# Two full tiles of the first layer run ahead of its tails, right behind the v stage

## The chip, the cores and the metric

The kernel runs on one core of one Trainium2 chip. The metric is the device time of one execution in microseconds; lower is better. A run is timed three times for the kernel before, and one further execution of it is profiled.

## What is computed

An attention over channels feeds two mixture-of-experts layers, the second with one more gate.

```python
# attention: q, k, v are (2, 5056, 256)
qn = q / (norm(q, axis=1) + 1e-6);  kn = k / (norm(k, axis=1) + 1e-6)
a = softmax(kn.transpose(0, 2, 1) @ qn / tau)            # 256 x 256 for each batch
x = (v @ a).reshape(10112, 256)
# layer 1: 8 experts, w1 (8, 256, 1024), w2 (8, 1024, 256)
logits = normalize(x) @ normalize(expert_emb).T / tau
e = argmax(logits);  gate = softmax(logits)[e]
x = gate * (relu(x @ w1[e]) @ w2[e])
# layer 2: as layer 1, with logits = x @ w_gate, and the output times sigmoid(x @ w_output_gate)[e]
```

With the inputs used here nearly all rows go to two of the eight experts (about 5,100 and 4,900 rows), and a handful to each of the others.

## The kernel before

**Attention and v stage.** q and k are multiplied first. Then the v stage makes x in 40 units of 256 rows, 20 for each batch, five units to a group. For a unit `u` TensorE transposes v two units ahead (`transpose_v(u + 2)`, L1426), multiplies the high and low halves of v and of the attention matrix (L1452) into banks 0 to 2, VectorE copies the result to SBUF (`take_x`, L1062), and ScalarE squares it (L784). While a group's units run, the group before is routed: `route` on VectorE in five parts (L1077 to L1122), the exponentials on ScalarE (`exps`, L793), the rank inside each expert by two small matmuls on TensorE (`rank`, L1433). Part 4 ends in `pos_ready`, the row positions of the group. The last group is routed behind the last unit.

**Scatter.** GpSimd writes each group's ten slots of 128 rows to `xbuf[0]` in DRAM by ten indirect transfers (`scatter_rows`, L640): each expert has a region of its own there, filled in order. Nothing else is on GpSimd's queue in this stage.

**Plan.** When all positions are there, TensorE counts the rows of each expert (`count`, L1468), and VectorE's `make_plan` (L1157 to L1193) turns the counts into the number of full tiles of 256 rows of each expert, the address and presence of a rest of up to 128 rows (its tail), and, behind `plan_ready`, the order of the experts by size (`order_ready`). On `plan_ready` SyncE and ScalarE write zero rows behind each region (`pad_region`, L441).

**Tails, then full tiles.** In each layer eight tails come first, in four pairs (`TP = 4`), with weights in float32 loaded to five slots (`TAIL_SLOT`; slot 3 is `raw[:, 0]`, slot 4 `raw[:, 1]`). SyncE loads the rows of a pair (`load_tails`, L520) after all scatters have landed and the pads of the pair are written. Then the full tiles run expert by expert in a loop over registers (`each_tile`): w1 and w2 are split into a high and a low half, and each product is three matmuls (L1595 for w1, L1608 for w2). ScalarE takes relu into `h_hi` (L917), VectorE the rest into `h_lo` (L1341). In the first layer the output `y` of tile n is routed for the second layer while tile n + 1 runs (`transpose_y` L1487, `y_logits` L1494, `y_route_1`, `y_rank` L1500, `y_route_2`), and GpSimd's `dispatch` copies it to `y_out` and scatters it to `xbuf[1]`.

**Order on the queues.** Each engine runs its program in the order written. SyncE's holds, in this stage: the loads of q and k, the v groups with the weights of three tail experts between them (`n == 2`, `n == 5`, and behind the last), pads, the tails' rows, more weights, the rows of the full tiles.

Of the kernel before, what the change touches and what calls it, by code (L numbers as in the profile page):

```python
# [23 lines left out]
I32 = mybir.dt.int32  # L24
# [7 lines left out]
def build(nc, q, k, v, tau, emb, moe_tau, w1_a, w2_a, w_gate, w_ogate, w1_b, w2_b, out):  # L32
# [26 lines left out]
    TSLOTS = 5  # L59
    TAIL_SLOT = ((3, 4, 0, 1, 2, 0, 1, 2), (0, 1, 2, 3, 4, 0, 1, 2))  # L60
# [5 lines left out]
    with ExitStack() as ctx:  # L66
# [97 lines left out]
        spare += [t[:, :, :].rearrange("p d t -> p (d t)") for t in (xT_hi, xT_lo)]  # L164
# [37 lines left out]
        PAD_ROW, TAIL_ROW, TILES, EXPERT, TAIL, BIG_PAIRS = 0, 1, 2, 3, 4, 5  # L202
        plan = [sb(f"plan_{m}", [P, 6, E], I32) for m in range(2)]
# [33 lines left out]
        base_ps = ps[:, 3, 0:E]  # L237
# [69 lines left out]
        tail_w2_in = [sem(f"tail_w2_in{i}") for i in range(TSLOTS)]  # L307
        order_ready = sem("order_ready")
# [8 lines left out]
        for m in range(2):  # L317
# [10 lines left out]
            L.tail_tags = sem(f"tail_tags_{m}")  # L328
            L.tail_h_done = sem(f"tail_h_done_{m}")
            L.tail_h_ready = sem(f"tail_h_ready_{m}")  # L330
            L.tail_half_done = sem(f"tail_half_done_{m}")
# [79 lines left out]
        def each_tile(eng, m, before_expert, body, tile, big, next_weights=None, last_body=None):  # L411

            ahead, behind = next_weights or (None, None)
            eng.reg_mov(tile, TP + 1)
            if m == 0:
                eng.reg_mov(big, 1)
# [27 lines left out]
        def _(sp):  # L444
# [36 lines left out]
            for n in range(B * NG):  # L481
                b, g = divmod(n, NG)
                if n == 2:
# [12 lines left out]
            load_tail_w2(sp, 0, 2)  # L496

            tile, big = sp.alloc_register("sp_tile"), sp.alloc_register("sp_big")
            for m, L in enumerate(layers):
# [11 lines left out]
                else:  # L511
                    n_end = sp.snap(tile)
                    hold(sp, layers[0].y_scattered, n_end * 16 * SUB)
                    hold(sp, layers[0].xT_ready, n_end + 1)
                def load_tails(n):
                    if n > 2:
                        sp.wait_ge(L.xT_ready, n - 1)
                    sp.wait_ge(padded[n - 1], 16 * SUB * (m + 1))
                    for i, row in enumerate(first_rows if n == 1 else tail_rows(n)):
                        sp.dma_start(x_of(n)[:, i, :], xbuf[m][bass.ds(row, P), :]).then_inc(L.x_in_even if n % 2 == 0 else L.x_in, 16)  # L520

                def w1_used(e):
                    sp.wait_ge(L.tail_h_done, 2 * (e + 1))

                def w2_used(e):
                    if e % 2 == 0:
                        sp.wait_ge(L.tail_half_done, e // 2 + 1)
                    else:
                        sp.wait_ge(L.tile_done, e // 2 + 2)
# [9 lines left out]
                def load_first_expert():  # L539
                    sp.wait_ge(order_ready, m + 1)  # L540
                    sp.wait_ge(L.tile_done, 2)
# [28 lines left out]
                def before_expert(pair, par, pairs):  # L570
                    return sp.value_load(plan[m][0:1, EXPERT, bass.ds(2 * pair + par, 1)], min_val=0, max_val=E - 1)

                def body(n, big, pair, par, t, e):
                    load_tile(n, e * CAP + t * (SUB * P))
                    if m == 0:
                        for ahead in range(3):
                            with sp.If(big < ahead + 5):
                                with sp.If(big > ahead + 3):
                                    sp.wait_ge(L.tile_done, TP + 1)
# [9 lines left out]
        def _(pool):  # L589
# [41 lines left out]
            for L in layers:  # L631
# [4 lines left out]
                pool.sem_inc(L.w2_split, 1)  # L636
            pool.sem_inc(const_ready, 1)  # L637
# [13 lines left out]
            def dispatch(n, y_out=y_out, y_pos_i=y_pos_i):  # L651
# [3 lines left out]
                if y_out is not y_last and (not isinstance(n, int) or n > 1):  # L655
                    hold(pool, L.y_scattered, (n - 1) * (16 * SUB))
# [20 lines left out]
            def for_tiles(m, move):  # L677
                for n in range(1, TP + 1):
# [11 lines left out]
            hold(pool, layers[0].y_scattered, pool.snap(tile) * (16 * SUB))  # L690
# [5 lines left out]
        def _(act):  # L696
# [98 lines left out]

            for u in range(UNITS + 1):
# [17 lines left out]
            exps(B * NG)  # L814

            def take_xT(L, n):
                act.wait_ge(L.xt_done, n)
                nc.scalar.activation(xT_hi[:, :, :].rearrange("p d t -> p (d t)"), xt_ps, ACT.Copy).then_inc(L.xT_hi, 1)
# [22 lines left out]

            tile, big = act.alloc_register("act_tile"), act.alloc_register("act_big")
            splits = act.alloc_register("act_splits")
            for m, L in enumerate(layers):
# [3 lines left out]
                take_tail_xT(L, 1)  # L848
# [8 lines left out]
                for n in range(1, TP + 1):  # L857
                    for i in range(2 * SUB):
                        s, half = divmod(i, 2)
                        act.wait_ge(L.tail_h_done, 2 * SUB * (n - 1) + i + 1)  # L860
                        nc.scalar.activation(h_t[:, s, 4 * half:4 * half + 4, :].rearrange("p c t -> p (c t)"), tail_h_ps(s, half),
                                             ACT.Relu).then_inc(L.tail_h_ready, 1)
                        if m == 0 and i == 1:
                            take_yT(n)
                        if m == 1 and (n, i) in ((2, 0), (2, 2)):
                            if i == 0:
                                act.wait_ge(L.tail_half_done, 1)
# [11 lines left out]
                        if n == TP:  # L879
                            for w in range(2):  # L880
                                (w1_piece if i < SUB else w2_piece)(L, 0, 0, 2 * (i % SUB) + w)
                    if n < TP:
# [5 lines left out]
                if m == 0:  # L888
                    copy_w2T(1)
                    take_yT(TP + 1)  # L890
# [41 lines left out]
        def _(dve):  # L932
# [131 lines left out]
            def route(b, g, part):  # L1064
# [46 lines left out]
                if part == 4:  # L1111
                    dve.wait_ge(rank_done, n)
                    V.tensor_tensor(base[:, :], base_ps, region, op=ALU.add).then_inc(route_step[10], 1)
# [9 lines left out]


            ROUTE_PARTS = ((0, 1), (2,), (3,), (4,), ())
            dve.wait_ge(qk_squared, B * NU)
            for u in range(UNITS + 1):
                if u:
# [22 lines left out]
            for part in range(5):  # L1151
                route(B - 1, NG - 1, part)

            def make_plan(m):

                dve.wait_ge(count_done, m + 1)
                V.tensor_copy(counts[:, :], count_ps)  # L1157
                dve.drain()
# [10 lines left out]
                                       op0=ALU.mult, op1=ALU.add).then_inc(plan_ready, 1)  # L1169

# [28 lines left out]
            def take_xT(L, n):  # L1199
                dve.wait_ge(L.xT_hi, n)  # L1200
                V.tensor_copy(tag_next[:, :, :], x_in[:, :, GATE:IDC + 1])
# [455 lines left out]
```

## Time and profile before

| | |
|---|---|
| median of three runs | 1323.67 us (1322.09 to 1325.58) |
| the profiled execution: its time | 1321.77 us |
| its span | 1319.9 us |
| TensorE busy | 1230.0 us, 93% of the span |
| VectorE, ScalarE, GpSimd busy | 717.5, 476.0, 327.1 us |
| mean granted clock of TensorE | 0.97 of full speed |

Times in the rows further down count from the start of the span. PE is TensorE, PEld its weight loads, DVE VectorE, ACT ScalarE, POOL GpSimd, SP SyncE; a letter q behind a name is the engine's instruction queue. The chain of waits is followed back from the last instruction to what released each step.

### The profile page before, as it was taken

What the parts mean: (1) busy time and instruction counts of PE and PEld (TensorE: products, weight loads), DVE (VectorE), ACT (ScalarE), POOL (GpSimd) and SP (SyncE); (2) the same over time, 40 slices, a digit from 0 to 9 for tenths busy, and PEclk for the clock granted to TensorE, in tenths of its full rate; (3) what the DMA queues carried; (4) which work ended last, traced back from release to release, by engine and by line L of the source; (5) the groups of instructions that cost most, each with busy time, mean ns of one, the idle gap of its engine ahead of it and who ended that gap; (6) DMA issues with size and microseconds to landing.
All of it is one profiled execution on the core that took longest, in us unless ns stands there. A gap on an engine that the chain in (4) does not pass through costs nothing.

```text
span 1319.9 us, 27734 instructions
## 1 busy us (share of the span) xinstructions
PE 1230.0 (93%) x9754; PEld 1204.3 (91%) x9755; DVE 717.5 (54%) x2535; ACT 476.0 (36%) x1138; POOL 327.1 (25%) x461
## 2 busy tenths in 40 slices
PE   7997852999999999999999968999999999999995
PEld 6886752999999999999999967999999999999995
DVE  5678871246655655666566561344444464444454
ACT  6566860233322322433233222333223342233342
POOL 1004774112222222112212222122212222222222
PEclk9999985989999999999999988999999999999998
DMA  8756645833411111111111139511111131111130
GB/s 314 282 187 229 222 167 194 294 123 126 157 49 43 39 49 45 38 41 41 49 41 41 49 128 304 182 45 44 44 44 48 42 109 40 48 48 40 48 102 31
DMA packets 75225, 137.62 MB, mean 104 GB/s; under 512 B 8836, under 2 KB 54799, under 8 KB 74160
## 3 DMA queue, kind: packets, MB, share of 16 engines
q1 hardware_dynamic: 47776, 82.19, 19.1%
q0 software_dynamic: 12288, 31.74, 6.6%
q10 hardware_dynamic: 15120, 23.16, 5.1%
q8 instruction: 23, 0.38, 0.1%
q14 instruction: 18, 0.15, 0.0%
HBM read 101.02 MB, written 38.57 MB: 106 GB/s over the span
## 4 chain that ended last, share of the span: by engine, by line
PE 81%; POOL 1%; DMA 1%; issue 1%; DVE 1%; ACT 0%; POOLq 0%; SPq 0%; DVEq 0%
PE ps L1608 35%; PE ps L1595 34%; PE ps L1533 4%; PE ps L1542 3%; PE ps L1480 3%; POOL dispatched L640 1%; PE ps L1518 1%; PE ps L1494 0%; DMA dispatched<-x_in_even,y_pos_last 0%; DMA x_in<-dispatched 0%; PE ps L1511 0%; PE ps L1487 0%; PE ps L1547 0%; DMA dispatched<-arena,pos_i 0%; DVE y_sb L1221 0%
## 5 line engine op out<-in xcount | busy, mean ns | idle before, releaser
L917 ACT ACTIVATE h_hi<-ps 128x256 fp32r<-128x256 f32 x624 | 240.0, 385 | 630.9 <-PE ps L1595 630.9
L1608 PE MATMUL ps<-w_hi,h_hi 128*128 128x272 f32 (+1 forms) x1248 | 361.8, 290 | 0.0
L1608 PE MATMUL ps<-w_hi,h_lo 128*128 128x272 f32 (+1 forms) x1248 | 356.0, 285 | 0.0
L1608 PE MATMUL ps<-w_lo,h_hi 128*128 128x272 f32 (+1 forms) x1248 | 355.2, 285 | 0.0
L1595 PE MATMUL ps<-xT_hi,w_hi 128*128 128x256 f32 x1248 | 353.6, 283 | 0.6 <-issue 0.5
L1595 PE MATMUL ps<-xT_lo,w_hi 128*128 128x256 f32 x1248 | 352.9, 283 | 0.0
L1595 PE MATMUL ps<-xT_hi,w_lo 128*128 128x256 f32 x1248 | 352.7, 283 | 0.0
L1341 DVE SCALAR_TENSOR_TENSOR h_lo<-ps,h_hi 128x256 fp32r<-128x256 f32 x624 | 260.1, 423 | 109.5 <-ACT h_hi L917 96.7
L1595 PEld LDWEIGHTS ps<-xT_hi,w_hi 128*128 128x128 f32 x1248 | 236.9, 190 | 1.0 <-issue 0.6
L1595 PEld LDWEIGHTS ps<-xT_lo,w_hi 128*128 128x128 f32 x1248 | 236.6, 190 | 0.0
L1595 PEld LDWEIGHTS ps<-xT_hi,w_lo 128*128 128x128 f32 x1248 | 236.6, 190 | 0.0
L1608 PEld LDWEIGHTS ps<-w_hi,h_lo 128*128 128x128 f32 x1248 | 235.6, 189 | 0.0
L1608 PEld LDWEIGHTS ps<-w_hi,h_hi 128*128 128x128 f32 x1248 | 235.2, 188 | 0.0
L1608 PEld LDWEIGHTS ps<-w_lo,h_hi 128*128 128x128 f32 x1248 | 235.0, 188 | 0.0
L1219 DVE COPY y_id<-tag_now 128x2 f32<-128x2 f32 x78 | 13.2, 169 | 287.0 <-PE ps L1608 287.0
L640 POOL DMA_INDIRECT dispatched<-arena,pos_i x80 | 79.0, 987 | 132.2 <-issue 126.1
L640 POOL DMA_INDIRECT out_dram<-y_out,y_id_i x88 | 86.5, 983 | 53.8 <-POOL y_out L671 38.9
L640 POOL DMA_INDIRECT dispatched<-y_out,y_pos_i x86 | 84.5, 982 | 52.2 <-POOL y_out L659 38.5
L670 POOL CAST y_id_i<-y_id 128x2 int32<-128x2 f32 x44 | 8.7, 197 | 348.0 <-DVE y_sb L1221 306.4
L1480 PE MATMUL ps<-ident,x_in 128*128 128x128 f32 x336 | 51.4, 276 | 35.9 <-DMA x_in<-dispatched 35.9
L659 POOL COPY y_out<-tag_out 128x4 f32<-128x4 f32 x43 | 8.1, 188 | 295.1 <-DVE y_pos_i L1283 295.1
L1410 PE MATMUL ps<-arena 128*128 128x256 f32 (+1 forms) x320 | 73.5, 391 | 6.9 <-POOLq L637 6.3
(240 smaller groups left out, 1525.6 us busy)
## 6 DMA issues: line engine op xcount, KB each, us to landing
x_in<-dispatched SPq DMA_DIRECT2D x80, 264.0 KB, 2.7
raw<-in_moe_w_dram ACTq DMA_DIRECT2D x14, 1024.0 KB, 7.5
arena<-in_moe_w_dram SPq DMA_DIRECT2D x12, 1024.0 KB, 10.1
arena<-in_q_dram SPq DMA_DIRECT2D x13, 640.0 KB, 4.9
arena<-in_k_dram SPq DMA_DIRECT2D x13, 640.0 KB, 6.7
raw<-in_moe_w_dram SPq DMA_DIRECT2D x6, 1024.0 KB, 7.5
v_sb<-in_moe_w_dram SPq DMA_DIRECT2D x6, 1024.0 KB, 6.5
v_sb<-in_v_dram SPq DMA_DIRECT2D x4, 1280.0 KB, 7.5
```

The source lines that it names most:

```text
L640: pool.indirect_dma_start(dst, bass.IndirectOffsetOnAxis(ap=index, axis=0), src, None, bounds_check=rows - 1, oob_is_err=False).then_inc(s ...
L670: nc.gpsimd.tensor_copy(y_id_i[:, :], y_id[:, :]).then_inc(ids_copied, 1)
L917: nc.scalar.activation(h_hi[:, c, :], h_ps(c, SUB * P), ACT.Relu).then_inc(h_hi_ready[c], 1)
L1219: V.tensor_copy(y_id[:, :], tag_now[:, :, 1])
L1341: V.scalar_tensor_tensor(h_lo[:, c, :], h_ps(c, SUB * P), 0.0, h_hi[:, c, :], op0=ALU.max, op1=ALU.subtract).then_inc(h_ready[c], 1)
L1410: last = T.matmul(s_ps(b, c), qk[0:r, j % QRING, 1, t * C + c * P:t * C + (c + 1) * P], qk[0:r, j % QRING, 0, t * C:(t + 1) * C], start=(j ...
L1480: last = T.transpose(xt_ps[:, d * SUB * P + s * P:d * SUB * P + (s + 1) * P], x_of(n)[:, s, d * P:(d + 1) * P], ident[:, :])
L1518: last = T.matmul(w2g_ps[:, c, :], w2T[d][:, c * P:(c + 1) * P], wg[:, d, :], start=d == 0, stop=d == CC - 1)
L1533: last = T.matmul(tail_h_ps(s, half)[:, c % 4 * P:(c % 4 + 1) * P], tail_w1[i][:, d, c * P:(c + 1) * P], xT_t[:, d, s * P:(s + 1) * P], st ...
L1542: last = T.matmul(y_ps[:, s * C:(s + 1) * C], h_t[:, s, c, :], tail_w2[i][:, c, :], start=c == 0, stop=c == FC - 1)
L1595: last = T.matmul(h_ps(c, SUB * P), w1_halves[w][:, par, d, c * P:(c + 1) * P], x_halves[x][:, d, :], start=(d == 0 and at == 0), stop=(d ...
L1608: last = T.matmul(big_y_ps(s, width), h_halves[h][:, c, s * P:(s + 1) * P], w2_halves[w][:, par, c, 0:width], start=(c == 0 and at == 0), ...
```

## The change

Two full tiles of the first layer (`EARLY = (2, 0)`) are taken out of its loop and run as straight code between the v stage and the tails. They hold the first 512 rows of the expert that has most rows of the first batch. What it does in detail:

- VectorE chooses the expert (`choose_early`) from the rank product of the second batch's first group, which counts all rows of the first batch; six small operations behind part 4 of that group's routing.
- SyncE waits for the choice ahead of the v load of the last group (`n == 7`), then loads the expert's w1 and w2 (1 MB each) to `raw[:, 0]` and only then the v group. The first tail expert's weights, which share `raw[:, 0]`, are loaded behind the v stage, after the early split, and no longer at `n == 2`. The rows of the two tiles are loaded once the first batch's scatters have landed.
- ScalarE makes the high halves of the weights in eight pieces in units 35 to 40, VectorE the low halves of w1 in units 37 to 40 and those of w2 between the splits of the first tile.
- TensorE transposes the first tile's rows in the last unit, runs tile 1, counts, runs tile 2. The rank of the last group stands between the two halves of tile 1's w2 product.
- The last group's routing stands on VectorE behind tile 1's splits; its exponentials on ScalarE behind the second tile's rows; the plan behind tile 2's splits and `y_route_1` of tile 1's output.
- The plan gives the chosen expert two full tiles fewer and a first row 512 further on (`FIRST_ROW`). The counters of tiles shift by two.

```diff
+    EARLY = (2, 0)
...
+                if n == 7:
                     sp.wait_ge(norm_done, B)
-                    load_tail_w1(sp, 0, 0)
-                    load_tail_w2(sp, 0, 0)
+                    sp.wait_ge(early_chosen, 1)
+                    e = sp.value_load(early_i[0:1, 0:1], min_val=0, max_val=E - 1)
+                    sp.dma_start(w1_raw[:, 0, :, :], w1_d[0][e]).then_inc(early_in, 16)
+                    sp.dma_start(w2_raw[:, 0, :, :], w2_d[0][e]).then_inc(early_in, 16)
...
                 load_group(v_sb[:, n % 2, :], v[b], g, v_in[n % 2])
+            for g in range(NG):
+                sp.wait_ge(scattered[g], 16 * G)
+            sp.dma_start(x_of(1)[:, :, :], xbuf[0][bass.ds(e * CAP, SUB * P), :].rearrange("(s p) r -> p s r", p=P)).then_inc(layers[0].x_in, 16)
+            sp.dma_start(x_of(2)[:, :, :], xbuf[0][bass.ds(e * CAP + SUB * P, SUB * P), :].rearrange("(s p) r -> p s r", p=P)).then_inc(layers[0].x_in_even, 16)
             sp.wait_ge(vt_done, B * NG * PAIRS)
             load_tail_w1(sp, 0, 2)
             load_tail_w2(sp, 0, 2)
+            sp.wait_ge(early_w1_lo, 1)
+            load_tail_w1(sp, 0, 0)
+            sp.wait_ge(early_w2_lo, 1)
+            load_tail_w2(sp, 0, 0)
...
+            EARLY_AT = {35: (0,), 36: (1,), 37: (2,), 38: (3,), 39: (4, 5), 40: (6, 7)}
+                if u == UNITS:
+                    take_xT(layers[0], 1)
+                for i in EARLY_AT.get(u, ()):
+                    early_piece(i)
...
+            for n in range(1, EARLY[0] + 1):
+                for c in range(FC):
+                    act.wait_ge(h_done[c], n)
+                    nc.scalar.activation(h_hi[:, c, :], h_ps(c, SUB * P), ACT.Relu).then_inc(h_hi_ready[c], 1)
+                    if n == 2 and c == 2:
+                        take_yT(n)
+                if n == 1:
+                    take_xT(layers[0], n + 1)
+                    exps(B * NG)
...
+            def choose_early():
+                V.scalar_tensor_tensor(key[:, :], base_ps[NG], float(E), descend, op0=ALU.mult, op1=ALU.add)
+                dve.drain()
+                V.tensor_reduce(big_count[:, :], key[:, :], axis=AX, op=ALU.max)
...
+                V.tensor_scalar(early_i[:, :], big_count[:, :], -1.0, float(E), op0=ALU.mult, op1=ALU.add).then_inc(early_chosen, 1)
...
+                            if g == NG + 1 and part == 4:
+                                choose_early()
...
+                if u > UNITS - WPIECES:
+                    early_w1_piece(u - (UNITS - WPIECES + 1))
...
+            take_xT(layers[0], 1)
+            for c in range(FC):
+                split_h(c, 1)
...
+                if c % 2 == 0:
+                    early_w2_piece(c // 2)
+            take_xT(layers[0], 2)
+            for part in range(5):
+                route(B - 1, NG - 1, part)
+            take_counts(0)
+            take_y(layers[0], 2)
+            for c in range(FC):
+                split_h(c, 2)
...
+            dve.wait_ge(lg_done, 2)
+            for part in range(4):
+                y_route_1(2, part, lg_ps)
             make_plan(0)
+            y_route_2(2)
...
+            def early_tile(n):
+                L = layers[0]
+                pe.wait_ge(L.xT_ready, n + 1)
+                for c in range(FC):
...
+                    if n == 2 and c == 1:
+                        transpose_y(n)
+                    if n == 2 and c == 4:
+                        y_logits(n)
+                if n == 1:
+                    transpose_x(L, 2)
+                    pe.wait_ge(early_w2_lo, 1)
+                pe.wait_ge(L.y_ready, n)
+                for s in range(SUB):
...
+                    if s == 0:
+                        rank(B * NG) if n == 1 else y_rank(n)
+                last.then_inc(L.tile_done, 1)
+
+            pe.wait_ge(early_w1_lo, 1)
+            pe.wait_ge(x_copied, UNITS)
+            early_tile(1)
+            pe.wait_ge(pos_ready, B * NG)
+            count(seen[:, :])
+            early_tile(2)
```

## Rows read from the trace of the kernel before

**Rows 1.** The page, busy time of the engines: share of the span, instructions.
```profile
PE 1230.0 (93%) x9754; PEld 1204.3 (91%) x9755; DVE 717.5 (54%) x2535; ACT 476.0 (36%) x1138; POOL 327.1 (25%) x461
```

**Rows 2.** Windows: length, busy us of PE, PEld, DVE, ACT, POOL; clock; DMA share; GB/s.
```profile
200.00:210.00 10.00, 0.00 (x0) 0.00 (x0) 0.85 (x6) 0.00 (x0) 7.71 (x8) 0.50 0.59 215
```

**Rows 3.** Time line of PE, v stage: start, us, engine, line, what.
```profile
171.48 0.60 PE L1426 MATMUL ps<-ident,v_sb 128*128 128x128 f32 x4
...
187.80 0.28 PE L1452 MATMUL ps<-w_hi,h_lo 128*128 128x264 f32 x1
```

**Rows 4.** Chain of waits, 120 to 312 us: start, us, what.
```profile
215.58 2.35 DMA dispatched<-arena,pos_i
...
220.92 1.13 PE ps L1480 x4
...
241.02 0.80 PE ps L1494 x8
```

**Rows 5.** Time line of POOL, first scatters of the last two groups.
```profile
189.88 0.98 POOL L640 DMA_INDIRECT dispatched<-arena,pos_i  x1 [0.30 <-issue]
...
202.73 0.98 POOL L640 DMA_INDIRECT dispatched<-arena,pos_i  x1 [0.30 <-issue]
```

**Rows 6.** Time line of DVE: routing of two groups, and the plan.
```profile
163.61 0.17 DVE L1122 TENSOR_TENSOR pos_i<-pos,penalty 128x10 int32<-128x10 f32 x1
...
191.36 0.23 DVE L1077 TENSOR_SCALAR rnorm<-ssq,taus 128x10 f32<-128x10 f32 x1 [2.53 <-ACT ssq L788]
...
194.27 0.45 DVE L1103 CAST here<-upto 128x8 bf16<-128x8 f32 x1
...
196.12 0.17 DVE L1122 TENSOR_TENSOR pos_i<-pos,penalty 128x10 int32<-128x10 f32 x1
...
197.93 0.17 DVE L1168 SCALAR_TENSOR_TENSOR plan<-full_f,tables 128x8 int32<-128x8 f32 x1
...
200.98 0.15 DVE L1193 TENSOR_SCALAR plan<-big_i 128x1 int32<-128x1 int32 x1
```

**Rows 7.** Chain of waits over the whole span, first full tiles of layer 1.
```profile
291.69 7.96 PE ps L1595 x48
...
306.28 5.70 PE ps L1595 x48
...
318.59 5.70 PE ps L1595 x48
```

**Rows 8.** Time line of SP's transfers: the start is that of the issue.
```profile
123.33 0.38 SPq L405 DMA_DIRECT2D raw<-in_moe_w_dram  x1
...
131.09 0.34 SPq L452 DMA_DIRECT2D v_sb<-in_v_dram  x1
...
155.80 0.33 SPq L452 DMA_DIRECT2D v_sb<-in_v_dram  x1
...
199.51 2.07 SPq L441 DMA_DIRECT2D dispatched<-pad_rows  x2
```

**Rows 9.** Windows of 2 us, columns as in rows 2.
```profile
136.00:138.00 2.00, 2.00 (x20) 1.95 (x20) 1.93 (x8) 1.64 (x7) 1.39 (x3) 1.00 0.88 342
138.00:140.00 2.00, 1.89 (x16) 1.68 (x15) 1.93 (x6) 1.29 (x5) 1.16 (x2) 1.00 0.42 156
...
164.00:166.00 2.00, 1.78 (x15) 1.57 (x15) 1.59 (x3) 1.52 (x6) 1.57 (x2) 1.00 0.29 106
...
190.00:192.00 2.00, 0.00 (x0) 0.00 (x0) 0.57 (x3) 1.97 (x3) 1.70 (x2) 0.59 0.58 220
```

**Rows 10.** DMA issues, 85 to 300 us: count, KB each, median us to landing.
```profile
v_sb<-in_v_dram SPq DMA_DIRECT2D x3, 1280.0 KB, 6.8
```

**Rows 11.** Time lines of ACT and DVE: weight pieces, the low half of x.
```profile
269.37 1.14 ACT L759 ACTIVATE w_hi<-raw 128x512 fp32r<-128x512 f32 x2
...
275.22 2.50 DVE L1051 TENSOR_TENSOR w_lo<-raw,w_hi 128x512 fp32r<-128x512 f32 x4
```

**Rows 12.** DMA issues, 196 to 219 us, columns as in rows 10.
```profile
dispatched<-pad_rows SPq DMA_DIRECT2D x2, 264.0 KB, 4.0
```

More of the change, by code:

```diff
@@ L327, in build @@
             L.y_scattered = sem(f"y_scattered_{m}")
[L328 to L331, printed above, removed]
+            L.early = EARLY[m]
+            L.tails = m * TP
             L.raw_in = [sem(f"raw_in{r}_{m}") for r in range(2)]
@@ L636, in _ @@
                 pool.sem_inc(L.w2_split, 1)
+            for signal in (layers[0].y_ready, layers[0].y_copied, yt_done, yT_ready, lg_done, y_shifted, y_exp_ready, y_hot_ready,
+                           y_rank_done, y_pos_ready, tags_copied):
+                pool.sem_inc(signal, 1)
             pool.sem_inc(const_ready, 1)
@@ L677, in for_tiles @@
             def for_tiles(m, move):
-                for n in range(1, TP + 1):
+                for n in range(2 if m == 0 else 1, EARLY[m] + TP + 1):
                     move(n)
@@ L689, in _ @@
             pool.wait_ge(plan_ready, 2)
-            hold(pool, layers[0].y_scattered, pool.snap(tile) * (16 * SUB))
+            hold(pool, layers[0].y_scattered, (pool.snap(tile) - 1) * (16 * SUB))
             for_tiles(1, store)
@@ L847, in _ @@
                     pad_region(act, m, SUB * n + 1, padded[n])
[L848 removed]
+                if m == 0:
+                    y_exps(EARLY[0])
+                take_tail_xT(L, L.early + 1)
                 for n in range(2, TP):
@@ L1432, in rank, with transpose_x @@
                 pe.wait_ge(hot_ready, n)
-                T.matmul(base_ps, before[:, :], here[:, :], start=True, stop=False)
-                T.matmul(base_ps, ones_b[:, :], seen[:, :], start=False, stop=True).then_inc(rank_done, 1)
+                T.matmul(base_ps[n - 1], before[:, :], here[:, :], start=True, stop=False)
+                T.matmul(base_ps[n - 1], ones_b[:, :], seen[:, :], start=False, stop=True).then_inc(rank_done, 1)
+            def transpose_x(L, n):
+                if isinstance(n, int) and n <= L.early + TP:
+                    mine = (n + 1) // 2 * 16 if n <= L.early else L.early // 2 * 16 + (n - L.early + 1) // 2 * (16 * SUB)
+                    pe.wait_ge(L.x_in_even if n % 2 == 0 else L.x_in, mine)
+                else:
+                    pe.wait_ge(L.x_in, (n - L.early // 2) * 16)
+                for s in range(SUB):
+                    for d in range(CC):
+                        last = T.transpose(xt_ps[:, d * SUB * P + s * P:d * SUB * P + (s + 1) * P], x_of(n)[:, s, d * P:(d + 1) * P], ident[:, :])
+                last.then_inc(L.xt_done, 1)
             v_halves = (v_hi, v_lo)
@@ L1464, in _ @@
                     rank(u // PAIRS)
-            rank(B * NG)
             def count(onehots_seen):
                 T.matmul(count_ps, ones_b[:, :], onehots_seen, start=True, stop=True).then_inc(count_done, 1)
-            pe.wait_ge(pos_ready, B * NG)
-            count(seen[:, :])
-            def transpose_x(L, n):
-                if isinstance(n, int) and n <= TP:
-                    pe.wait_ge(L.x_in_even if n % 2 == 0 else L.x_in, (n + 1) // 2 * (16 * SUB))
-                else:
-                    pe.wait_ge(L.x_in, n * 16)
-                for s in range(SUB):
-                    for d in range(CC):
-                        last = T.transpose(xt_ps[:, d * SUB * P + s * P:d * SUB * P + (s + 1) * P], x_of(n)[:, s, d * P:(d + 1) * P], ident[:, :])
-                last.then_inc(L.xt_done, 1)
             def transpose_y(n):
```

212 lines of the change are left out of this document (142 added, 70 removed).

## The prediction

> **What bounds the kernel now.** I read the page first: TensorE is busy for 93% of the span [rows 1], so time is won only where it idles or where its work goes away. The windows show the one long hole: between 200 and 210 us it does nothing at all [rows 2]. The last product of the v stage starts at 187.80 [rows 3], the first transpose of the tails at 220.92. The chain of waits says what fills the hole: GpSimd's last scatter, issued at 215.58, lands 2.35 us later, then the first rows are read back and at 220.92 TensorE starts [rows 4]. GpSimd's own time line shows that this is a queue and not a latency: ten scatters take 12.85 us (189.88 to 202.73), one group follows the other [rows 5]. The positions of the last group are written at 196.12 [rows 6], 6.4 us before their turn; so the last routing has 6.4 us of slack and the plan, ready at 198.1, nearly 20 us. From 300 us on the chain is matmuls alone: a full tile costs 12.31 us (306.28 to 318.59), 5.70 of it the 48 products with w1 [rows 7].
>
> **What goes away.** Two full tiles leave the loop of the first layer, 2 x 12.31 = 24.6 us, all on the chain. The weights change at the same two places of the loop as before, so nothing else of it gets cheaper. What comes back is whatever the tails start later than 220.92.
>
> **The v stage.** The largest expert is known only after the routing of the second batch's first group. Its positions are written at 163.61 [rows 6]; behind it come six new 128x8 operations with drains. The plan's thirteen steps of that kind take 3.05 us (197.93 to 200.98) [rows 6], 0.235 each, so the choice is out at 163.8 + 6 x 0.235 = 165.2. SyncE waits for it ahead of the last v load, which went out at 155.80 before [rows 8]. From a signal on the plan (198.1) to SyncE's first transfer went 1.4 us (199.51) [rows 8], with a register load between, as here: the weights are issued at 166.6, 2 MB, and the last v group (1.2 MB) behind them. The same sequence stands in the trace: weights at 123.33, a v group at 131.09 [rows 8], and the DMA engines full until some 138.5 [rows 9], 15 us from the first issue, beside the same scatters. So the v rows land at 181.6; their transposes ran at 171.48 [rows 3]. Delay 10.1 us. The lower bound is a v load that does not stand behind the weights: issued at 167.5, and 6.8 us to landing [rows 10], 174.3, so +2.8. The upper bound I set at +13, 3 us more for the transfer.
>
> The rows do not show whether v is served behind the weights or beside them. The Trainium skill ("DMA: Bandwidth & Descriptors", Queues, rings and completion order) says that each DMA engine consumes the descriptors of a queue in ring order, so v would come last: 10.1 us. If both shared evenly, v would be done when 2.4 of 3.3 MB are, 15 x 2.4 / 3.3 = 11 us, and the delay 6 us, the total 4 us better. I keep 10.1, from the 15 us of the rows.
>
> Ten idle microseconds also cost clock: after the last product at 188.1 the granted clock is 0.59 in 190 to 192 [rows 9], the lower level soon after. Coming back costs up to 2.3 us (7.96 against 5.70 for the same 48 products behind a pause [rows 7]); I take 1.7, since part of the first units is waits anyway. ScalarE gets eight weight pieces of 0.57 us and VectorE four of 0.63 in the last six units [rows 11], engines that these units already keep nearly full: at most 4.6, at least 0 if they fall into waits; I take 1.5, as only those ahead of the last bank exchange hold TensorE. VectorE's 1.4 us for the choice are hidden by the wait for v. The v stage ends at 188.1 + 10.1 + 1.7 + 1.5 = 201.4.
>
> **The early tiles.** Tile 1 starts behind VectorE's last copy, the last low piece and the low half of x, three operations of 512 columns, some 0.63 each [rows 11], with hand-overs 2.3 us: 203.7. Its own cost is 12.3, plus 1 for the clock (between 0 and 2.3), plus a wait in the middle: the last group's routing now stands on VectorE behind the tile's splits and behind the second x tile, and the rank matmul stands between the halves of its w2 product. The first half is 2.85 us (half of 5.70), while x and the routing from 191.36 to 194.27 and its end [rows 6] take some 4.7: a wait of 1.9. Tile 1 ends at 203.7 + 15.2 = 218.9.
>
> The scatters: the next-to-last group's positions come 13.3 late, at 201.4, and its turn was 189.88, so GpSimd idles. Its ten end at 214.2; the last positions come at about 216.9, are scattered by 229.7 and landed at 232.1.
>
> Tile 2 holds up the plan, because VectorE makes it behind the tile's splits and the routing of tile 1's output: 5.7 for w1, 1.2 for the transposes and the logits between (0.80 [rows 4] and a short set of transposes), 1.0 for the last split, 2 for the routing, 1.3 for the plan (197.93 less the count's wait [rows 6]): 218.9 + 11.2 = 230.1. SyncE and ScalarE then pad: issue 1.4, landing 4.0 [rows 12], 235.5. Before, this hid under the scatters; now it ends after them (232.1). From the landing to TensorE 3.0 us (215.58 + 2.35 = 217.93, to 220.92 [rows 4]): 238.5. TensorE itself is done with tile 2 at about 232, so the plan and the pads end the wait. SyncE also reloads the first tail expert's weights, 2 MB issued behind the early splits near 205 and 211: landed long before. Behind GpSimd's last scatter its copy of tile 1's output waits, and VectorE's next output for it: done near 234, hidden by the pads.
>
> **Sum.** The tails start 238.5 - 220.9 = 17.6 us later; -24.6 + 17.6 = -7.0. The profiled execution took 1321.77 us (span 1319.9), so 1314.8; the median of the runs, 1323.67, is 1.9 above it, so 1316.7 on that scale.
>
> **Rivals.** (a) *The v load hardly waits*: the delay is +2.8, with 1 for clock and pieces. Then the v stage ends near 191.9, the plan is ready near 220 and the tails start 7 to 8 us late: -17, 1306.7. For it: the DMA engines have room then (share 0.29 in 164 to 166 [rows 9]); against it: the 15 us for the same three transfers. 0.15.
> (b) *Nothing measurable*: pieces and pauses cost their upper ends (v +13, 2.3, 4.6; both tiles 2 us longer), the tails start 25 us late: 0, 1324. For it: VectorE and ScalarE then carry every step of the chain. 0.14.
> (c) *Slower, by the clock alone*: the early tiles run at the lower of the two levels. A product costs 0.119 us in the loop (5.70 / 48) and twice that there: 192 products, +22.8, and +16 in all, 1339; it decides once over 93 of the 192 run slow (7.0 + 4.0 over 0.119). For it: the tile has waits ahead of it, in its middle and behind it, and a first tile behind pauses ran slow [rows 7]. Against it: that one lost 2.3 us only, and the next 48 products of the kind were back at 5.70. The Trainium skill ("TensorE: Matmul & The Clock Gate", A second HAM failure mode: psum-queue depth-cycling) says that short idles between groups of matmuls, if frequent, make the clock swing between its levels; that would be this case. 0.10.
>
> **How the numbers follow.** My forecast, -4 to -14, has 0.61. A measurement here tells about 0.3%, 4.0 us, from no change. Faster: 0.61 + 0.15 = 0.76, of which I move 0.02 to the middle for delays at the forecast's edge: 0.74. Same 0.16, slower 0.10. The likeliest case alone lies between 1310 and 1320. For 8 in 10 I take in most of (a) and of (b): 1305 to 1325; (c) and a better end than all lower bounds are left out.
>
> **What would show it.** A hole of some 10 us on TensorE near 171 that ends with a v transfer; the six operations of the choice near 164; GpSimd idle ahead of its last two groups; the early tiles between about 204 and 232; the plan near 230, pads next, the first tail transpose near 238; the loop with 37 full tiles instead of 39 in the first layer at the same 12.3. Wrong if the first v hole is small, if scatters rather than pads are last, or if the granted clock stays low through the early products.

## The result, and the profile after

The changed kernel takes 1311.9 us (median of 4 runs, 1310.77 to 1312.74); the kernel before took 1322.88 beside it (4 runs, 1321.79 to 1325.58). The ratio is 0.9909, interval 0.9893 to 0.9926: 11.0 us faster, where 7.0 was forecast. The profiled executions differ by 9.5 us (1312.25 against 1321.77), their spans by 9.4 (1310.5 against 1319.9).

The page's busy line shows little of it: TensorE does the same work in a shorter span [rows 1].

```profile
PE 1233.1 (94%) x9764; PEld 1208.0 (92%) x9765; DVE 721.5 (55%) x2527; ACT 480.0 (37%) x1146; POOL 324.6 (25%) x457
```

The window that was empty [rows 2] now holds TensorE for 7.56 of 10 us (columns as there):

```profile
200.00:210.00 10.00, 7.56 (x51) 7.59 (x52) 7.01 (x17) 6.23 (x17) 7.29 (x9) 0.83 0.69 234
```

TensorE's waits, in us in total, times, longest: first one line of the kernel before (120 to 310 us), then the changed kernel (160 to 310 us). The long wait for the tails' rows has shrunk from 24.4 to 5.2 us, and one for the v rows is new:

```profile
PE ps L1480 <- DMA x_in<-dispatched: 24.4, 1, 24.4
```

```profile
PE ps L1543 <- DMA v_sb<-in_v_dram: 7.8, 1, 7.8
...
PE ps L1561 <- DMA x_in<-dispatched: 5.2, 1, 5.2
PE ps L1645 <- DVE xT_lo L1291: 2.6, 1, 2.6
```

The chain of waits, to be read against [rows 4] and [rows 7]. It runs from the late v rows through the v stage, tile 1, tile 2, VectorE's plan and SyncE to the first transpose of the tails at 236.16, which was at 220.92. Then come the loop's tiles, 12.31 us apart as before, but 37 instead of 39 in the first layer.

```profile
167.76 12.53 DMA v_sb<-in_v_dram
...
202.44 6.75 PE ps L1645 x42
...
228.69 0.18 DVE plan L1249
...
231.16 0.85 SPq L524
...
233.46 0.36 SPq L541
...
234.01 2.11 DMA x_in<-dispatched
...
236.16 1.13 PE ps L1561 x4
...
307.32 8.10 PE ps L1749 x48
...
322.06 5.70 PE ps L1749 x48
...
334.37 5.70 PE ps L1749 x48
```

SyncE's transfers (the start is that of the issue), against [rows 8]: the two weight transfers stand directly ahead of v.

```profile
165.78 0.41 SPq L497 DMA_DIRECT2D raw<-in_moe_w_dram  x1
166.31 0.39 SPq L498 DMA_DIRECT2D raw<-in_moe_w_dram  x1
166.74 0.59 SPq L462 DMA_DIRECT2D v_sb<-in_v_dram  x1
167.76 0.48 SPq L466 DMA_DIRECT2D v_sb<-in_v_dram  x1
```

VectorE's and GpSimd's time lines, against [rows 6]: the choice is out at 164.69, the last positions are written at 216.32.

```profile
163.20 0.17 DVE L1173 TENSOR_TENSOR pos_i<-pos,penalty 128x10 int32<-128x10 f32 x1
...
164.54 0.15 DVE L1188 TENSOR_SCALAR early_i<-big_count 128x1 int32<-128x1 f32 x1
...
216.32 0.17 DVE L1173 TENSOR_TENSOR pos_i<-pos,penalty 128x10 int32<-128x10 f32 x1
```

GpSimd writes eight groups of ten scatters. Counted in tens from the end, the last two groups of the kernel before start at 191.17 and 204.01, one scatter later than the two starts that [rows 5] gives for them:

```profile
191.17 0.98 POOL L640 DMA_INDIRECT dispatched<-arena,pos_i  x1 [0.30 <-issue]
...
204.01 0.98 POOL L640 DMA_INDIRECT dispatched<-arena,pos_i  x1 [0.30 <-issue]
```

In the changed kernel GpSimd idles 9.36 us ahead of the third group from the end, 0.57 ahead of the next and 4.15 ahead of the last. The rows are the first scatters of these three groups and the last scatter of all; before, these groups followed each other without a gap.

```profile
186.87 0.97 POOL L665 DMA_INDIRECT dispatched<-arena,pos_i  x1 [9.36 <-DVE pos_i L1173]
...
200.68 0.98 POOL L665 DMA_INDIRECT dispatched<-arena,pos_i  x1 [0.57 <-issue]
...
217.37 0.98 POOL L665 DMA_INDIRECT dispatched<-arena,pos_i  x1 [4.15 <-DVE pos_i L1173]
...
228.93 0.98 POOL L665 DMA_INDIRECT dispatched<-arena,pos_i  x1 [0.30 <-DVE plan L1249]
```

So the account of the two profiles is: tails 236.16 - 220.92 = 15.24 us later, and 2 x 12.31 = 24.62 us less in the loop, together -9.4. The rest of the two profiles differs by stretches that cancel each other (end of the section on the prediction).

### The profile page after: what moved, and what is told of

Its sections match the earlier page's. It is cut to its first block, busy times and chain, and to the rows that moved or that the text cites. A ratio compares the mean times of both kernels' runs of the same rounds, so it can differ in the third digit from the quotient of the medians.

```text
span 1310.5 us, 27774 instructions
## 1 busy us (share of the span) xinstructions
PE 1233.1 (94%) x9764; PEld 1208.0 (92%) x9765; DVE 721.5 (55%) x2527; ACT 480.0 (37%) x1146; POOL 324.6 (25%) x457
## 4 chain that ended last, share of the span: by engine, by line
PE 88%; DVE 5%; ACT 2%; DMA 2%; issue 1%; SPq 1%; POOL 0%; DVEq 0%; ACTq 0%; POOLq 0%
PE ps L1762 34%; PE ps L1749 33%; PE ps L1527 5%; PE ps L1686 4%; PE ps L1695 3%; PE ps L1561 3%; PE ps L1645 1%; DMA v_sb<-in_v_dram 1%; PE ps L1582 1%; DVE arena L1113 1%; DVE h_lo L1108 1%; DMA arena<-in_k_dram 1%; PE ps L1634 1%; ACT L818 0%; PE ps L1543 0%
## 5 line engine op out<-in xcount | busy, mean ns | idle before, releaser
L1762 PE MATMUL ps<-w_hi,h_hi 128*128 128x256 f32 (+1 forms) x1216 | 352.4, 290 | 0.0
L1762 PE MATMUL ps<-w_hi,h_lo 128*128 128x256 f32 (+1 forms) x1216 | 346.7, 285 | 0.0
L1762 PE MATMUL ps<-w_lo,h_hi 128*128 128x256 f32 (+1 forms) x1216 | 346.0, 285 | 0.0
L1749 PE MATMUL ps<-xT_hi,w_hi 128*128 128x256 f32 x1216 | 343.8, 283 | 0.8 <-issue 0.8
L1749 PE MATMUL ps<-xT_hi,w_lo 128*128 128x256 f32 x1216 | 343.2, 282 | 0.0
L1749 PE MATMUL ps<-xT_lo,w_hi 128*128 128x256 f32 x1216 | 343.2, 282 | 0.0
L1749 PEld LDWEIGHTS ps<-xT_hi,w_hi 128*128 128x128 f32 x1216 | 230.2, 189 | 0.9 <-issue 0.9
L1749 PEld LDWEIGHTS ps<-xT_lo,w_hi 128*128 128x128 f32 x1216 | 229.9, 189 | 0.0
L1749 PEld LDWEIGHTS ps<-xT_hi,w_lo 128*128 128x128 f32 x1216 | 229.9, 189 | 0.0
L1527 PEld LDWEIGHTS ps<-arena 128*128 128x128 f32 (+1 forms) x320 | 61.5, 194 | 16.7 <-POOLq L662 6.8
```

The lines of the kernel that those rows point to most:

```text
L1527: last = T.matmul(s_ps(b, c), qk[0:r, j % QRING, 1, t * C + c * P:t * C + (c + 1) * P], qk[0:r, j % QRING, 0, t * C:(t + 1) * C], start=(j ...
L1749: last = T.matmul(h_ps(c, SUB * P), w1_halves[w][:, par, d, c * P:(c + 1) * P], x_halves[x][:, d, :], start=(d == 0 and at == 0), stop=(d ...
L1762: last = T.matmul(big_y_ps(s, width), h_halves[h][:, c, s * P:(s + 1) * P], w2_halves[w][:, par, c, 0:width], start=(c == 0 and at == 0), ...
```

## The experiments

The theory: the whole price of the change is what the tails start later, and most of that is made by the early weights, which stand, with the wait for the choice, ahead of the last v load. The rivals: the price lies in the clock, in the weight pieces or in the plan. Each time stands beside runs of the kernel before on the same chip.

**The v load first.** The changed kernel, with the choice's wait, the register load and the two weight transfers moved behind the last v load:

```
                 if n == 7:
                     sp.wait_ge(norm_done, B)
-                    sp.wait_ge(early_chosen, 1)
-                    e = sp.value_load(early_i[0:1, 0:1], min_val=0, max_val=E - 1)
-                    sp.dma_start(w1_raw[:, 0, :, :], w1_d[0][e]).then_inc(early_in, 16)
-                    sp.dma_start(w2_raw[:, 0, :, :], w2_d[0][e]).then_inc(early_in, 16)
...
                 load_group(v_sb[:, n % 2, :], v[b], g, v_in[n % 2])
+            sp.wait_ge(early_chosen, 1)
...          # and the other three lines, as above
```

> The last v group is loaded ahead of the choice and of the early weights; nothing else differs from the changed kernel. Theory (the wait for v passes one for one into the start of the tails): TensorE's 7.8 us hole before that group's first transposes goes, and with it some 1.7 us at the lower clock, so 9 to 10 us less than the changed kernel, near 1302 us. Rival (scatters, plan and pads would end about as late anyway): 4 us less or nothing, 1308 us or more.

Measured: 1302.83 us (1300.86 to 1304.14), ratio 0.9845 (0.9828 to 0.9861), 9.1 us below the changed kernel's median. The wait for v is gone from TensorE's list of waits, and the wait for the tails' rows is what it was:

```profile
PE ps L1561 <- DMA x_in<-dispatched: 5.3, 1, 5.3
```

Tile 1 starts at 194.33 instead of 202.44 and the tails at 228.14 instead of 236.16: 8.0 us, against the 7.8 of the wait that was removed. What stands ahead of the last v load costs nearly as much as the whole change gives. The edit takes two things from there, the wait for the choice (v goes out at 157.27, no longer at 166.74) and the 2 MB. By an estimate the 2 MB make nearly all of the 7.8 us: issued at 165.8, right behind the choice, and with 6.8 us to landing [rows 10], v would be there at 172.6, when TensorE came to it (180.33 - 7.77 = 172.56).

In the trace of the changed kernel the packets of this queue run in the order of issue: those of the v group, of 9,216 bytes each, begin at 174.29 us, when seven eighths of w2's have begun, and their last ends at 179.24. So v was served behind the weights and not beside them, which the rows ahead of the prediction could not show. By the Trainium skill ("DMA: Bandwidth & Descriptors", Queues, rings and completion order) each DMA engine consumes the descriptors of a ring in order; this order of the packets, and the 12.53 us from the issue of v's last piece to its landing, agree.

**The wait alone.** The kernel before, with no early tile, but with the 2 MB of the first tail expert moved from ahead of the third v load to ahead of the last, behind the positions that the choice needs:

```
-                if n == 2:
+                if n == 7:
...
+                    sp.wait_ge(pos_ready, NG + 1)
```

> The kernel before, with the first tail expert's 2 MB moved from the third v load to right ahead of the last one, behind the positions of the second batch's first group; no early tiles. Theory: the v stage ends some 10 us later, the last group's positions come after GpSimd's turn for them, and the time is 8 to 10 us above the kernel before, near 1332 us. Rival (GpSimd's queue of scatters hides it): the 6.4 us of slack take most of it, 3 us above or less.

Measured: 1328.52 us (1327.7 to 1330.49), ratio 1.0049 (1.0032 to 1.0065): 6.1 us slower, between what theory and rival expected. TensorE's waits, and GpSimd's first scatter of the third group from the end:

```profile
PE ps L1481 <- DMA x_in<-dispatched: 22.7, 1, 22.7
PE ps L1427 <- DMA v_sb<-in_v_dram: 6.6, 1, 6.6
```

```profile
184.40 0.98 POOL L641 DMA_INDIRECT dispatched<-arena,pos_i  x1 [6.82 <-DVE pos_i L1123]
```

The wait for v is there (6.6 us), and it passes on through GpSimd: its queue, which had no gap, idles 6.82 us ahead of that group. The last group's positions are late too (203.91 against 196.12), but they still come 6 us ahead of that group's turn (210.11), and there is no further gap; the step of the theory that had them come after their turn did not happen. So the rows of the tails are issued 6.1 us late (224.31 against 218.23), and the time follows. The wait for v is a loss in itself, also without early tiles.

**The plan early.** The changed kernel, with the whole plan on VectorE ahead of tile 2's splits:

```
             take_counts(0)
+            make_plan(0)
             take_y(layers[0], 2)
...
-            make_plan(0)
             y_route_2(2)
```

> The changed kernel with the plan made right behind the count, ahead of the second early tile's splits; the splits come some 5 us later. Theory of the prediction (plan and pads end the wait for the tails, the scatters only 1 to 3 us before them): the release passes to the scatters, 1 to 2 us less than the changed kernel, or nothing if the later second tile then ends the wait itself. Rival (the plan alone sets the start of the tails): 5 us less or more.

Measured: 1319.3 us (1316.34 to 1321.38), ratio 0.9969 (0.9958 to 0.9981): 7.4 us slower than the changed kernel, a miss of every expectation. Two of TensorE's waits are new:

```profile
PE ps L1603 <- DVE y_sb L1300: 4.7, 1, 4.7
PE ps L1561 <- issue: 3.7, 1, 3.7
```

The plan's 5 us stand ahead of VectorE's copy of tile 1's output, and TensorE waits 4.7 us for that copy in the middle of tile 2. ScalarE's pads do not come early: in its queue they stand behind tile 2's relus, so SyncE's first pads go out at 224.11 and ScalarE's at 236.44. SyncE, ahead of the tails' rows, waits for the scatters first and then for ScalarE's pads. So the scatters took over from the plan, as the theory had it, but late pads came last:

```profile
SPq L530 <- DMA dispatched<-arena,pos_i: 8.1, 1, 8.1
SPq L539 <- DMA dispatched<-pad_rows: 3.2, 1, 3.2
```

And once the rows are there (241.58), TensorE needs 3.4 us more ("issue") for the eight register loads ahead of the tails, which it takes up at 239.0, near the end of tile 2 (count, ns least, median, longest, first and last start):

```profile
L1679 PEldq TENSOR_LOAD <-plan x8: 295/304/641, 239.0 to 244.0; - x8
```

The tails start at 244.98, 8.8 us later than in the changed kernel. Of these, 4.0 lie ahead of tile 1 (206.44 instead of 202.44), in a stage that the edit does not touch; the granted clock was 0.50 from 198 to 204 there, and 1.00 in the changed kernel up to 202. How the 7.4 us of the medians split in this way is not known.

**The load doubled.** The changed kernel, with 2 MB more, a tail expert's weights a second time, ahead of the last v load; the first weight piece waits for them too:

```
                     sp.dma_start(w2_raw[:, 0, :, :], w2_d[0][e]) ...
+                    sp.wait_ge(tail_w1_in[4], 16)
+                    sp.wait_ge(tail_w2_in[4], 16)
+                    sp.dma_start(tail_w1[4], w1_d[0][1]).then_inc(early_in, 16)
+                    sp.dma_start(tail_w2[4], w2_d[0][1]).then_inc(early_in, 16)
...
-                    act.wait_ge(early_in, 32)
+                    act.wait_ge(early_in, 64)
```

> The changed kernel with 2 MB more ahead of the last v load (a tail expert's weights, loaded a second time to where they are). Theory: v lands 7 to 8 us later and the whole time rises by as much, near 1319.5 us. Rival (partly covered by what follows): 4 us or less, 1316 us or less.

Measured: 1321.34 us (1316.77 to 1323.09), ratio 0.9981 (0.9965 to 0.9996), 9.4 us above the changed kernel. The wait grows from 7.8 to 14.2 us:

```profile
PE ps L1547 <- DMA v_sb<-in_v_dram: 14.2, 1, 14.2
```

The tails' rows and the first full tile move by the same 6.2 us (233.46 to 239.64, 307.32 to 313.53): behind the v load nothing takes such a delay up. This is also the price of 2 MB ahead of v, without the wait for the choice. The remaining 3 us of this profile fall into a stretch of the loop that the change does not touch (last section).

**The pieces in the wait.** The changed kernel, with six of ScalarE's eight weight pieces and VectorE's four w1 pieces moved from the last units into the wait for v:

```
-            EARLY_AT = {35: (0,), 36: (1,), 37: (2,), 38: (3,), 39: (4, 5), 40: (6, 7)}
+            EARLY_AT = {UNITS: (6, 7)}
             for u in range(UNITS + 1):
+                if u == UNITS - PAIRS - 2:
+                    for i in range(6):
+                        early_piece(i)
...          # VectorE, ahead of split_v in the same unit
+                if u == UNITS - PAIRS - 2:
+                    for i in range(WPIECES):
+                        early_w1_piece(i)
...
-                if u > UNITS - WPIECES:
-                    early_w1_piece(u - (UNITS - WPIECES + 1))
```

> The changed kernel with six of the eight ScalarE pieces and all four VectorE pieces of the early weights moved out of the last five units of the v stage and in front of the split of the last v group, where both engines were idle for more than 7 us (VectorE 174.8 to 182.1, ScalarE 174.0 to 181.5) because TensorE waited for v. The last two ScalarE pieces follow the last unit. Theory (the pieces lengthen the units, as the prediction's term of 1.5 us had it): from the first transpose of the last v group to the last v product the stage took 19.6 us with the pieces in it, and takes 18.0 to 18.3 here; tile 1 starts and the tails start 1 to 1.5 us sooner, and the time is 1.0 to 1.5 us below the 1311.9 us of the changed kernel. Rival 1 (the whole excess over the 16.6 us of before is the clock after the wait): 19.3 to 19.6 us again, time within 0.5 us. Rival 2 (the weights land too late to fit into the wait): the split of the last group comes 1 us or more later and the time is 0 to 2 us above.

Measured: 1310.11 us (1309.06 to 1314.43), ratio 0.9908 (0.9891 to 0.9925), which is not to be told from the changed kernel's 0.9909. So the time decides nothing; the profile does. TensorE's time line, the end of the wait for v and the start of tile 1:

```profile
181.28 1.12 PE L1547 MATMUL ps<-ident,v_sb 128*128 128x128 f32 x4 [8.24 <-DMA v_sb<-in_v_dram]
...
201.68 0.36 PE L1649 MATMUL ps<-xT_hi,w_hi 128*128 128x256 f32 x1 [1.56 <-DVE xT_lo L1295]
```

From one to the other 20.4 us, against 22.1 in the changed kernel (180.33 to 202.44): 1.7 us less, 0.7 of it in the stage, and 1.0 in the wait for the low half of x, in front of which one piece less stands. So the pieces did cost about what the forecast had for them, but more than half of it behind the stage. One thing more differs: behind this shorter wait (1.56 us instead of 2.56) the granted clock stays at 1.00 through the first products of tile 1, where it fell in the changed kernel (next section).

```profile
202.00:204.00 2.00, 2.00 (x19) 1.00 1.03 423
```

**The regions early.** The variant with the v load first, and only the plan's first six operations, the rows of pads and tails, moved behind tile 2's fifth split, where VectorE waits for TensorE:

```
-            def make_plan(m):      # split in two; the second part stays
+            def plan_regions(m):
...
+                if c == 4:
+                    plan_regions(0)
             dve.wait_ge(lg_done, 2)
```

> The variant with the v load ahead of the early weights, with one more edit: the plan's first six operations (1.05 us on VectorE, which give the rows of the pads and the tails) stand behind the fifth split of tile 2, into a stretch where VectorE waits for TensorE, and the rest of the plan stays where it was; so the rows are known about 4.5 us sooner (215.9 instead of 220.4), and pads and register loads of SyncE, ScalarE and TensorE follow sooner. In the variant without the edit the rows of the first tails were issued at 225.40 at the end of SyncE's chain of register loads, and TensorE took them up at 228.14. Theory (GpSimd's last scatter, issued at 220.74, lands at most 3.9 us later as in the kernel before, and is right behind SyncE's chain): x rows issued at 224.4 to 225.2, tails 0.2 to 1.0 us sooner, time 0 to 1.0 us below the 1302.8 us of the variant. Rival 1 (SyncE's register loads and the pads set the start alone): tails as soon as TensorE has done its eight register loads, 222.8 + 3.4 = 226.2, so 1.9 us sooner and time 1300.9. Rival 2 (the operations delay tile 2's splits, as the whole plan did): tile 2 ends over 1 us later and the time is 0.5 to 2 us above.

Measured: 1301.49 us (1300.76 to 1307.54), ratio 0.9842 (0.9825 to 0.9858), the same as the variant without it. SyncE's waits show why: the plan no longer ends the last of them, GpSimd's scatters do (in the variant without the edit SyncE did not wait for them at all).

```profile
SPq L530 <- DMA dispatched<-arena,pos_i: 4.6, 1, 4.6
```

The last scatter, issued at 220.87, took 4.03 us to land (2.35 in the kernel before). The tails start at 228.07 instead of 228.14. Two chains end at nearly the same time: plan and register loads, and positions and scatters. Shortening the first alone gave nothing; that the second alone would give nothing either was not run, and follows only from SyncE not having waited for it in the variant.

**The last routing in tile 1.** The same variant, with the other chain shortened too: the last group's routing between tile 1's splits, its exponentials and its rank forward, and the w2 pieces waited for one by one:

```
-                if c % 2 == 0:
-                    early_w2_piece(c // 2)
+                for part in {0: (0,), 1: (1,), 3: (2,)}.get(c, ()):
+                    route(B - 1, NG - 1, part)
+                if c in (2, 4, 5, 6):
+                    early_w2_piece((2, 4, 5, 6).index(c))
+            for part in (3, 4):
+                route(B - 1, NG - 1, part)
             take_xT(layers[0], 2)
-            for part in range(5):
-                route(B - 1, NG - 1, part)
...          # TensorE, tile 1
+                    rank(B * NG)
                     transpose_x(L, 2)
```

> The variant with the v load ahead of the early weights and the early regions, with one more edit: the routing of the last group of rows is moved forward into tile 1. Its first three parts stand between tile 1's splits on VectorE (behind the first, second and fourth one), its exponentials behind the third relu on ScalarE, its rank behind tile 1's first products on TensorE, and its last two parts ahead of the split of tile 2's x; the four VectorE pieces of w2 stand behind the third, fifth, sixth and seventh split, and TensorE waits for them one by one instead of for all four. In the variant without the edit, the last positions released GpSimd at 209.31 us, its last scatter was issued at 220.87 and took 4.03 to land, and the tails' first transpose came at 228.07, while TensorE had been done with tile 2 at 222.8. Theory (positions, ten scatters, their landing, x rows: this chain sets the start of the tails, and behind it TensorE's eight register loads of 3.4 us): positions at 204.5 to 206, the last scatter landed at 220 to 221.5, x rows there by 224, and the tails start at 226.2 to 226.6, where TensorE's register loads end; time 1.3 to 1.9 us below the 1301.5 us of the variant. Rival 1 (VectorE is full in tile 1, so that the moved operations hold up the splits): tile 1 ends 1.5 to 2.5 us later, and the time is 0 to 1 us above. Rival 2 (something else sets the start, the pads or SyncE): tails within 0.3 us and the same time.

Measured: 1299.55 us (1298.12 to 1304.3), ratio 0.9831 (0.9808 to 0.9854), the lowest median of all, though not to be told from the two variants above by these intervals. GpSimd's first scatter of the last group, then the chain of waits:

```profile
206.20 0.98 POOL L665 DMA_INDIRECT dispatched<-arena,pos_i  x1 [1.38 <-DVE pos_i L1174]
```

```profile
217.78 4.28 DMA dispatched<-arena,pos_i
...
222.39 0.36 SPq L541
...
222.94 2.14 DMA x_in<-dispatched
225.12 1.13 PE ps L1570 x4
```

The positions come 3.1 us sooner and so do the scatters (209.31 to 206.20), and the tails start at 225.12, 2.95 sooner than without this edit; 1.6 of that (and of the 3.1) is an earlier stage in this profile (tile 1 starts at 192.89 instead of 194.48), which leaves some 1.4 to the edit. That the tails would wait for TensorE's register loads was not seen: its wait for x is still 4.9 us. GpSimd's gap has shrunk to 1.38 us, so its ten scatters of 1.28 us are nearly a full queue again, as in the kernel before.

## Why the prediction was right, step by step

The mechanism was the one forecast up to the plan, and the step sizes were near; the last link came out near for another reason. Most of the difference is in three terms.

- **The choice and the weights.** Forecast 165.2 and 166.6, measured 164.7 and 165.78. The positions came 0.4 us sooner, the six operations started 0.25 us apart (0.235 worked out from the plan's), and from the choice to the first weight transfer it took 1.1 us instead of 1.4.
- **The v delay, +10.1.** The transposes went from 171.48 to 180.33, +8.9. The 15 us that the forecast took from weights and v group in the middle of the run were 14.5, and v was served behind the weights, as forecast (first experiment). Rival (a), a v load that hardly waits, has not come true; the first experiment, which also takes the wait for the choice away from v, shows what such a load gives: 1302.8 us, against 1306.7 worked out for the rival, in which v still went out behind the choice.
- **Clock and pieces, 1.7 + 1.5.** The stage from the first late transpose to the last product took 19.6 us, against 16.6: 3.0, forecast 3.2. That the sum agrees is in part luck. Without most of the pieces the stage still took 18.8 (fifth experiment), so the clock's part was some 2.2 and that of the pieces some 0.7; the pieces' other 1.0 fell behind the stage, into the 2.3 us that the forecast had ahead of tile 1 (measured 2.6). The granted clock shows the first part (columns: length, TensorE's busy us, clock, DMA share, GB/s):

```profile
184.00:186.00 2.00, 2.00 (x13) 0.55 0.00 0
186.00:188.00 2.00, 2.00 (x19) 1.00 0.00 0
...
202.00:204.00 2.00, 1.56 (x9) 0.71 0.81 205
204.00:206.00 2.00, 2.00 (x11) 0.50 1.00 336
206.00:208.00 2.00, 2.00 (x18) 0.93 0.81 320
```

- **Tile 1, 203.7 to 218.9.** Measured 202.44 to 217.8, 15.4 us against 15.2. In the three lower rows the clock falls once more, after the 2.6 us wait for the low half of x, and is back by 207: 42 products took 6.75 us, 1.8 more than at 0.119 each. This is rival (c) for some 3 us, over about 15 of the 192 products; it did not last over 93. The clock cost more here than the forecast's 1 us, and the waits in the tile less (0.4 and 1.0 instead of 1.9); the two made up for each other. The rule on short idles between groups of matmuls (the Trainium skill, "TensorE: Matmul & The Clock Gate", A second HAM failure mode: psum-queue depth-cycling) agrees with this one fall only; from 207 on, across the waits of 0.4 and 1.0 us, the tiles' products ran at full clock.
- **Tile 2 and the plan, 11.2 us.** Measured 11.06 (217.8 to 228.86).
- **The scatters, landed at 232.1.** The last one, issued at 228.93, took 2.6 us, so 231.5. But the prediction had read the turns of the groups one scatter too early [rows 5]: the last group's was 204.01 and its slack 7.7 us, not 6.4. And the longest gap, 9.36 us, came ahead of the third group from the end, whose positions wait for the late stage too (175.99 before, 185.82 now); the prediction had idle time only ahead of the last two.
- **From the plan to the tails, 8.4 us.** Here the step failed in its links, and measured 7.3; that the size was near is luck. The prediction put the landing of the pads at the end. SyncE's first two pads landed in 2.6 us, not 4.0, and what SyncE's chain shows from 228.89 to 233.46 are its own register loads for pads and tail rows, issued one behind the other; the prediction had one such load in its 1.4 us. Pads and scatters had landed before SyncE got to the rows; the last two experiments show that the scatters take over at once when the plan comes sooner. A third chain ended almost with the rows: TensorE's own eight register loads, from 228.9 on, were done at 235.8, 0.3 us ahead of the first transpose. The rows: SyncE's pads issued from 229 to 233 us (KB each, median us to landing), and TensorE's loads (columns as in the third experiment).

```profile
dispatched<-pad_rows SPq DMA_DIRECT2D x2, 264.0 KB, 2.6
```

```profile
L1679 PEldq TENSOR_LOAD <-plan x8: 301/444/899, 228.9 to 235.2; - x8
```

Rival (b) fell with these terms: the v delay and the pieces stayed far from their upper ends (8.9 of 13, 1.7 of 4.6). Its own terms add up to some 26 us, not 25.

Together the tails came 15.24 us late instead of 17.6: 0.8 from the start, 0.5 from the transfer, 1.1 from the last link. The loop gave 24.62 as forecast. The profile of before also holds a stretch of half clock in the loop that the one after lacks (last section), worth some 1.6 us (one tile of 13.9); 1.4 of it came back from the last full tile of the first layer to the first of the second (76.2 us before, 77.6 after), 0.8 of that ahead of the second layer's tails. So it is luck as well that the two terms alone give the -9.4 of the profiles. The rest of the 11.0 us lies in how the two profiles stand to the medians of their runs, which nothing here splits up.

## What to carry to other kernels

A transfer that is put on a queue ahead of one that is due delays that one, even when its own use is far off (2 MB more cost 6.2 us here): read for each moved load which transfer behind it is waited for first, and issue that one ahead. Where two chains end at the same place at nearly the same time, as plan and scatters here, shortening one alone can give nothing, and the next edit has to be read from the profile of the last. Work moved earlier in an engine's queue delays all that stands behind it there: look for the engine's own idle time, as the fifth split of tile 2 had it, and split the work to fit.

## What the runs showed of the hardware

The granted clock fell in the middle of the loop with TensorE busy throughout, and in some executions only. It was at the change of experts, where 16-column products stand end to end for some 3.5 us. The windows of the kernel before, of the doubled load and of the early regions (columns as above):

```profile
544.00:548.00 4.00, 4.00 (x26) 0.67 0.00 0
```

```profile
552.00:556.00 4.00, 4.00 (x29) 0.74 0.00 0
556.00:560.00 4.00, 4.00 (x20) 0.50 0.01 2
```

```profile
536.00:542.00 6.00, 6.00 (x45) 0.81 0.08 25
542.00:548.00 6.00, 6.00 (x34) 0.62 0.00 1
```

The profile of the wait alone has such a stretch too (0.64 from 552 to 556). In the profiles of the changed kernel, of the v load first, of the plan early, of the pieces in the wait and of the last routing in tile 1 the same stretch was at 1.00 throughout. It explains the 3 us that the doubled load lost in the loop (its first full tile of the first layer was 6.2 us late, its last 9.3), and why the profile of the early regions is 3.4 us longer than that of the variant it was built on (1305.8 against 1302.4) though its tails start at the same time. What decides whether the clock falls there was not tried.

Eight register loads on TensorE took 5.9 us in the third experiment and held the tails for 3.4 of them; in the changed kernel, while SyncE and ScalarE load from the same plan, they took 6.9 (why they are longer there was not tried), and SyncE needed 4.6 us from the plan to the rows. Instructions that no engine counts as busy were the last link of a chain.
